# Sixteen zero columns taken along by two narrow matmuls of one product of split halves

**Profile.** One profiled execution on the slowest core, in us unless ns is written; L12 is line 12 of the kernel. 1 busy time (PEld: TensorE's weight loads), 2 busy tenths in 40 slices (PEclk: granted clock), 3 DMA queues, 4 the chain that ended last, 5 costly groups with the idle time before them and its releaser, 6 DMA issues.

```text
span 1593.9 us, 26225 instructions
## 1 busy us (share of the span) xinstructions
PE 1584.7 (99%) x9582; PEld 1323.6 (83%) x9582; DVE 1089.4 (68%) x2044; ACT 762.4 (48%) x1722; POOL 249.3 (16%) x322
## 2 busy tenths in 40 slices
PE   8999999999999999999999999999999999999999
PEld 6888888888888888888888888888888888888887
DVE  5778776666767766663146777777777777777765
ACT  5564444444344444434455454545454545555543
POOL 5644031120404010000342000000000000000000
PEclk9999999999999999999999999999999999999999
DMA  9534132231313221200435353434353433444341
GB/s 198 139 88 119 34 113 53 68 87 41 118 26 110 54 80 35 67 15 5 138 99 182 106 159 106 155 91 152 106 159 106 142 119 117 126 133 132 106 132 54
DMA packets 174508, 162.11 MB, mean 102 GB/s; under 512 B 117280, under 2 KB 123424, under 8 KB 172080
## 3 DMA queue, kind: packets, MB, share of 16 engines
q0 software_dynamic: 44448, 96.54, 20.3%
q1 hardware_dynamic: 127280, 63.26, 14.5%
q10 hardware_dynamic: 2656, 0.66, 0.2%
HBM read 133.17 MB, written 27.26 MB: 101 GB/s over the span
## 4 chain that ended last, share of the span: by engine, by line
PE 99%; DVE 0%; DMA 0%; ACT 0%; issue 0%; SPq 0%; DVEq 0%; ACTq 0%
PE banks L705 25%; PE banks L709 25%; PE banks L635 24%; PE banks L689 15%; PE banks L692 7%; PE banks L817 1%; PE banks L805 1%; DMA shared<-in_k_dram 0%; PE banks L793 0%; PE banks L646 0%; ACT shared L1018 0%; DVE prob_sum L1329 0%; DVE hidden_in_parts L1476 0%; DVE prob_sum_inverse L1355 0%; SPq L405 0%
## 5 line engine op out<-in xcount | busy, mean ns | idle before, releaser
L709 PE MATMUL banks<-w_out_split,hidden_split 128*128 128x512 f32 x1728 | 441.5, 391 | 0.0
L705 PE MATMUL banks<-hidden_split,w_out_split 128*128 128x512 f32 x1728 | 418.0, 391 | 0.0
L635 PE MATMUL banks<-x_t_split,w_in_split 128*128 128x512 f32 x1716 | 409.3, 389 | 0.0
L705 PEld LDWEIGHTS banks<-hidden_split,w_out_split 128*128 128x128 f32 x1728 | 322.5, 188 | 67.7 <-issue 0.3
L635 PEld LDWEIGHTS banks<-x_t_split,w_in_split 128*128 128x128 f32 x1716 | 321.9, 188 | 66.9
L709 PEld LDWEIGHTS banks<-w_out_split,hidden_split 128*128 128x128 f32 x1728 | 303.9, 188 | 48.2
L1065 ACT ACTIVATE banks<-banks 128x512 f32<-128x512 f32 x144 | 84.6, 587 | 376.0 <-PE banks L635 375.5
L1401 DVE TENSOR_TENSOR hidden_split<-banks,hidden_split 128x512 fp32r<-128x512 f32 x144 | 99.6, 692 | 210.7 <-ACT banks L1070 209.6
L1138 ACT COPY hidden_in_parts<-banks 128x512 f32<-128x512 f32 x288 | 169.1, 587 | 140.8 <-PE banks L692 139.1
L689 PE MATMUL banks<-x_t_split,w_in_split 128*128 128x512 f32 x720 | 225.1, 394 | 0.2 <-DVE hidden_in_parts L1476 0.2
L1476 DVE TENSOR_TENSOR hidden_in_parts<-banks,hidden_in_parts 128x512 f32<-128x512 f32 x216 | 149.2, 691 | 81.8 <-ACT hidden_in_parts L1138 56.1
(11 more groups left out here) (101 smaller groups left out, 1347.0 us busy)
## 6 DMA issues: line engine op xcount, KB each, us to landing
w_in_split<-w_in_sums_split POOLq DMA_DIRECT2D x72, 1024.0 KB, 5.5
mlp_out_t<-stage SPq DMA_DIRECT2D x9, 1024.0 KB, 3.9
v_and_probs_t<-mlp_out_t SPq DMA_DIRECT2D x9, 1024.0 KB, 4.8
shared<-in_q_dram SPq DMA_DIRECT2D x68, 128.0 KB, 3.0
shared<-in_k_dram SPq DMA_DIRECT2D x68, 128.0 KB, 3.1
v_and_probs_t<-in_v_dram SPq DMA_DIRECT2D x66, 128.0 KB, 3.1
w_in_sums_split<-stage POOLq DMA_DIRECT2D x16, 512.0 KB, 3.0
out_dram<-stage SPq DMA_DIRECT2D x8, 1024.0 KB, 6.3
```

Source lines behind the costliest of these rows:

```text
L635: last = nc.tensor.matmul(h_ps[:, bank, :], w_in[:, kt, w, cols], x_t[:, par, x, kt, :], start=(kt == 0 and w == HI and x == HI), stop=(kt ...
L705: last = nc.tensor.matmul(acc[:, j, :], w_out[:, of_w, w, cols], hid[:, half, x, :], start=first, stop=end)
L709: last = nc.tensor.matmul(acc[:, j, :], hid[:, half, w, cols], w_out[:, of_w, x, :], start=first, stop=end)
```

**Starting point.**

| what | before |
|---|---|
| median of three runs | 1596.37 us |
| profiled execution, its own time | 1595.7 us |
| its span | 1593.9 us |
| TensorE matmuls busy | 1584.7 us (99%) |
| TensorE weight loads busy | 1323.6 us (83%) |
| VectorE busy | 1089.4 us (68%) |
| ScalarE busy | 762.4 us (48%) |
| GpSimd busy | 249.3 us (16%) |
| granted TensorE clock | 1.0 |

**Computes.**

```python
def _moe2_ref(x, w_in, w_out):
    h = x @ w_in
    beta = 1.0
    neg = h <= -beta
    pos = h >= beta
    mid = ~neg & ~pos
    g = np.where(pos, h, np.where(neg, 0.0, (h + beta) ** 2 / (4.0 * beta)))
    return (g @ w_out).astype(np.float32)

def reference(**kwargs):
    ...
    attn_out = _attn_ref(**attn_kwargs)          # softmax(q k^T / 8) v, by chunks of 64
    B, H, S, D = attn_out.shape
    x = np.ascontiguousarray(attn_out.transpose(0, 2, 1, 3)).reshape(B * S, H * D)
    x = _moe_ref(x=x, **moe_kwargs)              # relu(x w_in)^2 w_out
    return _moe2_ref(x=x, **moe2_kwargs)
```

**Patch.** The two narrow matmuls of the fifth product read 16 columns more, 272 in place of 256. These are zeros that lie in front of the sum of x in its buffer, and their results are added to the 16 columns of the bank below the upper half. For this the buffer of two of the four sums is laid out anew: for each row block j it holds 16 columns, then the high part and the low part side by side, so the wide matmuls now read 512 adjacent columns. GpSimd fills the zeros once, ahead of the second perceptron. The shared space in which that buffer lies grows by 64 columns, which moves what lies behind it.

```diff
--- before.py
+++ after.py
@@ -67,6 +67,9 @@
             (("sum", 3), ("quarter", 1, 1), 4, False),
             (("quarter", 1, 1), ("sum", 3), 6, False))
 NP = len(PRODUCTS)
+
+ZEROS = 16
+ALONE = 4
 CHAINED = 4
 ADDED = 3
 SUMS_IN_USE = (2, 1, 0, 3)
@@ -145,9 +148,9 @@
 
         stage = sb("stage", [P, KT, TILE])
 
-        with nc.sbuf_tensor("shared", [P, 9 * TILE], F32) as place:
+        with nc.sbuf_tensor("shared", [P, 9 * TILE + 4 * ZEROS], F32) as place:
             shared = place
-        x_sums_split = sb("x_sums_split", [P, 2, 2, 2, TILE // 2], F32R)
+        x_sums_split = sb("x_sums_split", [P, 2, 2, ZEROS + TILE], F32R)
         wide = sb("hidden_in_parts", [P, 4, 2, TILE // 2])
         h_clip = sb("hidden_clipped", [P, TILE])
         qk_in = shared[:, 0:4 * TILE].rearrange("p (a b n) -> p a b n", a=2, b=2)
@@ -163,7 +166,7 @@
         ident = sb("ident", [P, P])
 
         late_w_in = raw
-        late_w_out = (shared[:, 8 * TILE:9 * TILE], stage[:, 3, :])
+        late_w_out = (shared[:, 8 * TILE + 4 * ZEROS:], stage[:, 3, :])
         x_in = v_and_probs[:]
 
         w_raw = stage[:, 0, :].rearrange("p (m k n) -> p m k n", m=2, k=2)
@@ -176,7 +179,7 @@
         h_ps = banks[:, 5:7, :]
 
 
-        ident_zero, ident_ready = map(sem, ("ident_zero", "ident_ready"))
+        ident_zero, ident_ready, zeros_ready = map(sem, ("ident_zero", "ident_ready", "zeros_ready"))
         w_in_loaded = [sem(f"w_in_loaded{i}") for i in range(2)]
         w_out_loaded = [sem(f"w_out_loaded{i}") for i in range(2)]
         late_w_in_loaded = [sem(f"late_w_in_loaded{i}") for i in range(2)]
@@ -301,7 +304,7 @@
 
         def x_sum_split(c):
 
-            return x_sums_split[:, c, :, :, :] if c < 2 else x_t[:, 3 - c, :, 0:KT // 2, HALF:]
+            return x_sums_split[:, c, :, ZEROS:].rearrange("p j (w n) -> p w j n", w=2) if c < 2 else x_t[:, 3 - c, :, 0:KT // 2, HALF:]
 
         def parts(c):
 
@@ -606,6 +609,7 @@
                 if f == 12:
                     pool.wait_ge(h_ready, FT * LAST_A + 12)
                     load_w_sums(0, 0)
+                    nc.gpsimd.memset(x_sums_split[:, 0, :, 0:ZEROS].bitcast(F32), 0.0).then_inc(zeros_ready, 1)
             for t in range(TILES, END):
                 tile_of_pairs(t)
 
@@ -671,6 +675,8 @@
                     pe.wait_ge(chained, CHAINED * n + (2, 4, 5).index(p) + 1)
                 elif p == 6:
                     pe.wait_ge(added, ADDED * n + 2)
+                if p == ALONE and n == 0:
+                    pe.wait_ge(zeros_ready, 1)
                 if i == 0 and of_x[0] == "sum":
                     pe.wait_ge(x_sum_lo, 4 * (t - TILES) + SUMS_IN_USE.index(of_x[1]) + 1)
                 for w in (HI, LO):
@@ -689,7 +695,9 @@
                             nc.tensor.matmul(banks[:, bank, :].rearrange("p (x n) -> p x n", x=2), weights, moving,
                                              start=(begins and j == 0), stop=False, skip_group_check=True)
                         else:
-                            last = nc.tensor.matmul(banks[:, bank, HALF:], weights, moving[:, HI, :], start=False,
+                            zeros = ZEROS if p == ALONE else 0
+                            narrow = x_sums_split[:, of_x[1], j, 0:ZEROS + HALF] if zeros else moving[:, HI, :]
+                            last = nc.tensor.matmul(banks[:, bank, HALF - zeros:], weights, narrow, start=False,
                                                     stop=(j == 1), skip_group_check=True)
                 last.then_inc(product_ready, 1)
```

**Outcome.** Change in run time: +0.15%.

The changed kernel takes 1598.43 us (median of 22 runs, 1597.87 to 1599.09) against 1596.05 us (22 runs, 1595.65 to 1596.83) for the kernel before: 2.38 us more, a ratio of 1.0015 with a 95% interval of 1.0009 to 1.0021. It is slower by a small but measured amount. The forecast was 1597.1 us.

A forecast was written before the change was run, and what follows sets the result against it. The prediction took TensorE to bound the kernel from 840 us on. It added 1.04 us for the columns to 1596.37 us, giving 1597.4, shaded to 1597.1 us for stalls possibly won back; range 1592.5 to 1599.2 us.

The forecast's parts named there:

- TensorE sets the time: Second perceptron, from 840 us: TensorE busy 99% of the span, so added columns lengthen the kernel and other engines' short waits are hidden.
- the fill of zeros and the copies are off the path: GpSimd's one fill is off the path; ScalarE and VectorE write the same elements to the sum's new layout.
- A column costs about 0.45 ns: Fifth product's narrow matmuls: 16 columns are 7.2 ns, times 144 matmuls in 72 pairs, adding 1.04 us.
- no sign of a floor: Fifth product: wide and narrow matmuls cost the same per column, so 16 more columns cannot hide in a narrow one.
- perhaps 25 ns per pair are lost behind the product: Six matmuls behind the fifth product: about 25 ns lost per pair, 1.8 us in all; longer narrow ones could regain some.
- a shade of 0.3 us: Forecast lowered from 1597.4 to 1597.1 us for time the longer narrow pair could win back behind the fifth product.
- The wide matmuls now read 512 adjacent columns, priced at nothing: Wide matmuls of two sums read 512 columns contiguously instead of in two pieces; no time added or saved.
- The strongest other way: Wide matmuls or step out of fifth product lose a stall: 60 ns per pair, 4.3 us less; faster by over 0.2%: 0.21.
- a change within 0.2%: Whole kernel: time stays within 0.2% of the kernel before, given a chance of 0.67.

**Why the prediction was right in its range and wrong in its steps.**

The main cause of the slower time is where the matmuls' moving operand starts. The change keeps 16 columns (64 bytes) in front of each row block of two of the four sums of x. Of the seven products per pair of slices the third and the fifth read these sums, and their wide matmuls start 16 to 64 columns later than they would with the same order and no gap, which took 1595.92 us. With this layout alone, and no column added, the kernel took 1598.68 us against 1596.04 us; with the same 64 columns put behind the sums, so that all else is moved as much and only the sums start where they did, it took 1596.09 us against 1596.03 us. By the starts in the trace, 52 matmuls to a pair, the shift costs 40 ns per pair of slices (10373.3 ns in place of 10333.3 ns), 72 x 40 ns = 2.9 us; the two times lie 2.6 us apart. With the added columns read as well a pair takes 6.7 ns less (10366.6 ns), 0.5 us; the times of these two kernels, 1598.68 and 1598.43 us, are too close to show it. The sum by the trace is 2.4 us, and 2.38 us was measured.

- **TensorE sets the time; the fill of zeros and the copies are off the path.** Right. TensorE makes up 99% of the chain in both kernels, it is busy 1587.3 us in place of 1584.7, and the whole difference is found in the spacing of its matmuls.
- **A column costs about 0.45 ns, 7.2 ns for 16 of them, 1.04 us in all.** Right as a price. With the 16 columns read without any gap ahead of the operand, the two narrow matmuls took 246.6 ns in place of 232.5, so 7.05 ns each. In the changed kernel they took 253.3 ns against 230.8 with the gap alone, so 11.3 ns each: there the price was not as clean. As the cost of the added work on balance it was wrong, by the next point.
- **There is no sign of a floor under which the columns could hide; perhaps 25 ns per pair are lost behind the product, and a part might come back.** The loss was read rightly and valued too low. The five matmuls behind the two narrow ones start late by 27 ns in all. With the 16 columns read and no gap ahead of the operand, all of it was gone (1387.5 ns to 1360.0 for six matmuls), more than the 14.1 ns that the columns cost: 13.3 ns per pair gained, 0.96 us by the trace. In the changed kernel the six took 1370.0 ns, and 1389.2 ns with the gap alone. In the forecast this was only a shade of 0.3 us. The columns alone do not ensure it: with a gap in front of every high and every low part the same columns were read and the six took 1389.2 ns. And the narrow matmuls start 16 columns earlier whenever they read the added columns, so it is argued and not shown that the length of the matmul is what helps.
- **The wide matmuls now read 512 adjacent columns, priced at nothing.** Adjacency is in fact worth nothing: side by side without a gap the kernel took 1595.92 us against 1596.04. But this term stood for the whole new layout, and it left out that the operands' start moves. That is the step that failed, and it is the largest term of the outcome: 2.9 us by the trace where the sum had zero.
- **The strongest other way was a layout that removes a stall, 1593 us.** The layout did act on stalls, with the opposite sign. It made new ones in matmuls that had run at an undisturbed 226.7 ns: 236.7 and 233.3 ns in the fifth product.

The range of 1592.5 to 1599.2 us held the measured 1598.43, and a change within 0.2% was the likeliest case, as it came out. That is in part luck. No term or rival of the forecast led to more than 1597.4 us, and its +0.7 us had two errors of opposite sign: +2.9 us left out for the start address, and 1.2 us too much for the columns (1.0 us of columns less 0.3 us of shading, where they brought -0.5 us in this layout).

The Trainium skill, page "SBUF — State Buffer", section "Door 1: The DMA port swizzle", says that SBUF has lines of 16 bytes, that accesses within one line run at full bandwidth, and that each access that crosses to a new line pays a penalty. A shift of 64 bytes moves a dense operand by whole lines, so by that rule alone the time would have stayed at about that before; the measured 1598.68 us with the layout alone decides, and the rule does not account for it. The same page, section "Who interferes with whom", gives the matmul's moving operand and the weight load read ports that are independent. No run here tells whether the new stalls come from the pair of them.

What stays open is the mechanism. All stalls seen are some nanoseconds long, depend on the address and repeat in every pair. They do not follow from one operand's shift alone: with the gap and the old order (the high parts, then the low parts), both wide matmuls of the fifth product were shifted by 16 columns, and the two took 456.6 ns in place of 453.3, where the new order (high and low part side by side) made it 470.0; yet a pair took 10380.0 ns, more than with the new order. The weights, their addresses and the order of the matmuls were the same in every run, so the effect could be one between the two streams that TensorE reads, but no run moved the weights, and gaps of 32, 64 or 256 columns were not tried. Nor was a kernel run that has the zeros in place and the wide operands at their old start at the same time; that it would take about 1595.1 us (1596.05 - 0.96) is an estimate from the trace of the kernel that read 16 columns of the neighbouring data in place of zeros, without a gap. That kernel itself took 1596.92 us against 1596.03, as it had to rewrite one of the sums later and waited for that at eight ends of tiles.

**What to carry to other kernels.**

- Padding in front of an operand may cost time in a stream that is bound by TensorE, as it moves where the matmuls start to read. Put it behind, or check with a run of the layout alone. Here 64 bytes in front of each row block cost 2.9 us by the trace, three times the 0.96 us that the columns gained without them, and the same columns behind the operands cost nothing (1596.09 us against 1596.03).
- When a change adds work and moves data, run each part alone. Here the part meant as the cost was by the trace a gain of 0.5 us, and the part that looked like bookkeeping was a loss of 2.9 us.
- If matmuls repeat in a fixed pattern, average the start-to-start distance by position in the pattern. It shows effects of 5 ns, such as a narrow matmul's 119.2 ns in place of 113.3, that a timeline in steps of 10 ns doesn't.

**What was not expected of the hardware.**

- Sixteen columns more in the last short matmuls ahead of long ones can go with a shorter stream. After two matmuls of 256 columns (113.3 and 119.2 ns apart) the next five of 512 start 6.6, 9.2, 1.6, 5.8 and 4.1 ns late; after two of 272 columns without the gap they all run at 226.7 ns. With a gap in front of every high and every low part the train was there behind 272 columns too (1389.2 ns for six). Why it arises is open. The row of a weight load is 188 ns long, more than the 113.3 ns between two short matmuls, which would suggest loads that lag behind. But in the kernel before, around the fifth product, each load starts 2 to 5 ns after the matmul ahead of it, in the train too, and the second short matmul starts 110 ns after its load does, before that row ends; so the rows do not show a lag.
- The distance of undisturbed matmuls is 226.7 ns for 512 columns and 113.3 ns for 256, at a granted clock of 1.0 (2.4 GHz): 544 and 272 cycles, so one sixteenth more than one column per cycle.
- The start address of a dense fp32r operand matters at a step of 64 bytes. With the row blocks of the fifth product's sum 16 and 32 columns later than without a gap, the distances behind its two wide matmuls were 236.7 and 233.3 ns in place of 226.7, and the stalls reached matmuls that read other buffers (the sixth product took 695.8 ns in place of 685.8 with the layout alone). What a shift costs depends on the layout around it: with both wide matmuls 16 columns later, in the old order, they were 230.8 and 225.8 ns.
